# Layer 2's weight parts made anew in every pair of tiles, instead of parked in DRAM

**Profile.** The page is one execution under the profiler, slowest core; times in us unless marked ns, Lnnn a source line. Parts: engine busy times, 40 slices in busy tenths (PEclk is TensorE's granted clock), DMA queues, the critical chain, the costliest instruction groups (busy, mean ns, idle before and its releaser), DMA issues.

```text
span 833.8 us, 16168 instructions
## 1 busy us (share of the span) xinstructions
PE 825.6 (99%) x6355; PEld 687.2 (82%) x6355; DVE 381.5 (46%) x639; ACT 369.2 (44%) x677; POOL 304.7 (37%) x313
## 2 busy tenths in 40 slices
PE   8999999999999999999999999999999999999998
PEld 7998888888888888888888888888888888888886
DVE  7755255444543544542111344455444456444445
ACT  4643333343334333333443454466454456444543
POOL 6879617535453542220951310036800056100000
PEclk9999999999999999999999999999999999999999
DMA  8565334645554565551135044433464334344401
GB/s 264 180 209 135 105 96 144 206 146 172 155 164 161 161 187 179 147 155 55 38 98 187 20 156 147 152 136 111 153 226 152 133 133 164 139 152 138 146 20 75
DMA packets 65740, 118.76 MB, mean 142 GB/s; under 512 B 8161, under 2 KB 38242, under 8 KB 65666
## 3 DMA queue, kind: packets, MB, share of 16 engines
q1 hardware_dynamic: 65136, 117.54, 44.0%
q10 hardware_dynamic: 530, 0.20, 0.1%
HBM read 88.02 MB, written 21.63 MB: 131 GB/s over the span
## 4 chain that ended last, share of the span: by engine, by line
PE 95%; DVE 2%; POOL 1%; issue 1%; DMA 1%; SPq 0%; ACT 0%; DVEq 0%; POOLq 0%
PE h L1821 24%; PE acc L1849 23%; PE h L1896 20%; PE acc L1971 11%; PE pair L1971 8%; PE a_bank L1971 4%; PE pair L1738 1%; PE pair L1709 1%; PE a_bank L1652 1%; DMA arena<-in_rk 1%; PE a_bank L1751 1%; DVE xs_raw L1557 0%; POOL arena L845 0%; PE pair L1751 0%; PE a_bank L1675 0%
## 5 line engine op out<-in xcount | busy, mean ns | idle before, releaser
L1821 PE MATMUL h<-xs,win_hi 128*128 128x512 f32 (+1 forms) x636 | 173.9, 374 | 0.1
L1494 DVE TENSOR_TENSOR g_lo<-h,g_hi 128x512 fp32r<-128x512 f32 (+1 forms) x106 | 67.9, 640 | 218.7 <-ACT g_hi L1122 218.7
L1557 DVE TENSOR_TENSOR xs_raw<-xs_raw,h 128x512 f32<-128x512 f32 x120 | 79.8, 686 | 134.4 <-PE h L1896 132.6
L1821 PEld LDWEIGHTS h<-xs,win_hi 128*128 128x128 f32 x636 | 112.9, 188 | 21.2 <-issue 0.4
L1122 ACT ACTIVATE g_hi<-h 128x512 fp32r<-128x512 f32 (+1 forms) x106 | 59.2, 558 | 123.5 <-PE acc L1849 122.7
L1118 ACT ACTIVATE h<-h 128x512 f32<-128x512 f32 (+1 forms) x106 | 57.5, 543 | 101.0 <-PE h L1821 98.2
L845 POOL TENSOR_TENSOR arena<-arena 112x512 f32<-112x512 f32 x40 | 53.9, 1368 | 107.6 <-DMA arena<-in_rk 103.4
L1849 PE MATMUL acc<-g_hi,wout_hi 128*128 128x512 f32 (+1 forms) x318 | 85.0, 369 | 0.1
L1849 PE MATMUL acc<-g_lo,wout_hi 128*128 128x512 f32 (+1 forms) x318 | 84.9, 369 | 0.0
L1849 PE MATMUL acc<-g_hi,wout_lo 128*128 128x512 f32 (+1 forms) x318 | 84.9, 369 | 0.0
L1233 ACT ACTIVATE xs_raw<-h 128x512 f32<-128x512 f32 x82 | 49.1, 598 | 79.4 <-PE h L1896 77.0
(11 more groups left out here) (215 smaller groups left out, 1413.9 us busy)
## 6 DMA issues: line engine op xcount, KB each, us to landing
win_lo<-park SPq DMA_DIRECT2D x48, 384.0 KB, 3.4
park<-mid SPq DMA_DIRECT2D x43, 384.0 KB, 2.9
win_hi<-park SPq DMA_DIRECT2D x8, 1152.0 KB, 5.4
arena<-in_rk SPq DMA_DIRECT2D x46, 192.0 KB, 3.6
wout_hi<-park SPq DMA_DIRECT2D x7, 1152.0 KB, 5.4
mid<-in_wts SPq DMA_DIRECT2D x16, 384.0 KB, 7.1
win_hi<-park SPq DMA_DIRECT2D x8, 768.0 KB, 7.0
xs<-xt SPq DMA_DIRECT2D x117, 48.0 KB, 2.0
```

The source lines that it names most:

```text
L1494: dve.tensor_tensor(g_lo[:, g % 2, cols], h_cols(g), f32(g_hi[:, g % 2, cols]), ALU.subtract).then_inc(glo_done, 1)
L1557: dve.tensor_tensor(to, to, bank, op).then_inc(read, 1)
L1821: ins = pe.matmul(hb, w[:, f, kd, :], x_part(lo, par, kd)[:, c0:c1], start=i + kd == 0, stop=i == 2 and kd == KD - 1)
```

**Timings so far.**

| what | before |
|---|---|
| device time, median of 3 | 838.05 us (837.23 to 838.26) |
| the profiled execution | 835.63 us, span 833.8 us |
| TensorE matmul busy | 825.6 us (99%) |
| VectorE / ScalarE / GpSimd busy | 381.5 / 369.2 / 304.7 us |
| share of TensorE in the chain that ended last | 95% |
| parked rows written | 43 of 384 KB |
| ring rows loaded | 48 of 384 KB |
| loads of `park` into `win_hi` and `wout_hi` | 8 and 7 of 1152 KB, 8 or more of 768 KB |

**Reference program.**

```python
def _attn_ref(r, k, v, w, u):
    state = np.zeros((B, H, D, D), dtype=np.float32)
    for t in range(S):
        cur = np.einsum('bhd,bhe->bhde', u[None] * kt, vt)
        y[:, :, t] = np.einsum('bhd,bhde->bhe', rt, state + cur)
        state = w[None, :, :, None] * state + np.einsum('bhd,bhe->bhde', kt, vt)
def _moe_ref(x, w_in, w_out):      # layer 1
    h = x @ w_in
    g = h * (1.0 / (1.0 + np.exp(-1.702 * h)))
    return (g @ w_out)
def _moe2_ref(x, w_in, w_out):     # layer 2
    h = x @ w_in
    sp = np.log1p(np.exp(h))       # h itself above 20
    g = h * np.tanh(sp)
    return (g @ w_out)
```

**Patch.** The stage that parks is gone: no sums of weight blocks, high parts or low parts of layer 2 are made in tiles 1 to 4. Instead raw blocks of the weights are loaded in layer 2 for every triple (six loads) and every ring row (only the raw half). GpSimd makes the 15 sums of the next triple, ScalarE copies five rows and the ring's rows to their high parts, VectorE subtracts for the low parts, all between the steps that layer 2 already has. GpSimd's sums of x for the next pair (`wide_sums`) move to the third triple of a pair and ScalarE's `factor_hi` from the sixth factor on moves to the end of the last triple. TensorE's matmuls stay; its waits are now on the low parts made instead of on loads, row by row.

```diff
-        park = nc.dram_tensor("park", (CHUNKS, P, WIDE), F32, kind="Internal").ap()
...
             for q in range(PAIRS * TRIPLES):
                 p, j = divmod(q, TRIPLES)
...
+                elif q + 1 < PAIRS * TRIPLES:
+                    sp.wait_ge(x_ready, x_count(*divmod(q - 1, TRIPLES), len(X_CHAIN) - 1))
+                    sp.wait_ge(w_made, made_through(q, 4))
+                if j == TRIPLES - 1 and p + 1 < PAIRS:
+                    load_single(p + 1)
+                if q + 1 < PAIRS * TRIPLES:
+                    load_triple(q + 1)
...
-                if q + 2 < PAIRS * TRIPLES:
-                    sp.wait_ge(x_ready, x_count(p, j, len(X_CHAIN) - 1))
-                    load_triple(q + 2, 0, 3)
-                    load_triple(q + 2, 3, 5)
...
+            def triple_sums(q):
+
+                pool.wait_ge(w_raw_in, 96 * (q + 1))
+                n = made_before(q)
+                w, g = (lambda i: w_raw(q, i)), (lambda f, k: w_given(q, f, k))
+                place_free(q, 0)
+                combine(w(4), g(1, 0), g(1, 2), ALU.add)
+                combine(w(7), g(2, 1), g(2, 0), ALU.subtract)
+                combine(w(8), w(4), g(2, 2), ALU.add, n + 1)
...
-            for p in range(1, PAIRS):
-                wide_sums(p)
-                for r in IN_TURN[0:5]:
-                    factor_lo(p, r)
-                last_sums(p, 10, FACTORS)
-                for r in IN_TURN[5:]:
-                    factor_lo(p, r)
+            for q in range(PAIRS * TRIPLES):
+                p, j = divmod(q, TRIPLES)
+                more = p + 1 < PAIRS
+                if j == TRIPLES - 1 and more:
+                    last_sums(p + 1, 10, 13)
+                    single_sums(p + 1)
+                if q + 1 < PAIRS * TRIPLES:
+                    triple_sums(q + 1)
+                if j == TRIPLES - 1 and more:
+                    last_sums(p + 1, 13, FACTORS)
+                if j == TRIPLES - 3 and more:
+                    wide_sums(p + 1)
+                if j == TRIPLES - 2 and more:
+                    for r in IN_TURN[0:5]:
+                        factor_lo(p + 1, r)
+                if j == TRIPLES - 1 and more:
+                    for r in IN_TURN[5:]:
+                        factor_lo(p + 1, r)
...
+            def row_high(q, c):
...
+                act.activation(w_row(q, c)[:, 0:DM], w_row(q, c, triple_raw)[:, DM:WIDE], ACT.Copy).then_inc(w_hi, 1)
+
+            def ring_high(m):
...
                 y_first(q, 3, 5)
                 gate_x(q, 0, 3)
...
+                if follows:
+                    row_high(q + 1, 2)
+                    row_high(q + 1, 0)
+                    row_high(q + 1, 1)
+                for m in range(there, until - 1):
+                    ring_high(m)
                 gate_x(q, 1, 5)
...
                 gate_x(q, 5, 8)
...
+                if follows:
+                    row_high(q + 1, 3)
+                    row_high(q + 1, 4)
+                if until > there:
+                    ring_high(until - 1)
+                if more:
+                    for r in IN_TURN[6:]:
                         factor_hi(p + 1, r)
...
+            def ring_low(m):
+
+                dve.wait_ge(ring_hi, m + 1)
+                to = ring[m % RING][:, DM:WIDE]
+                dve.tensor_tensor(to, ring_raw[m % RING][:, DM:WIDE], f32(ring[m % RING][:, 0:DM]), ALU.subtract).then_inc(ring_lo, 1)
...
+            def row_low(q, c):
+
+                dve.wait_ge(w_hi, rows_before(*divmod(q, TRIPLES)) + (2, 0, 1, 3, 4).index(c) + 1)
+                dve.wait_ge(w_made, made_through(q, 4))
+                dve.tensor_tensor(w_row(q, c)[:, DM:WIDE], w_row(q, c, triple_raw)[:, DM:WIDE], f32(w_row(q, c)[:, 0:DM]), ALU.subtract).then_inc(w_lo, 1)
...
             def triple_of(q):
 
                 p, j = divmod(q, TRIPLES)
+                if q:
+                    row_low(q, 3)
+                    row_low(q, 4)
+                    if ring_through(q - 1) > (ring_through(q - 2) if q > 1 else 3):
+                        ring_low(ring_through(q - 1))
...
                 low(unit_of(q, 3))
...
+                if q + 1 < PAIRS * TRIPLES:
+                    row_low(q + 1, 2)
+                    row_low(q + 1, 0)
+                for m in range((ring_through(q - 1) if q else 3) + (2 if p and j == 0 else 1), ring_through(q)):
+                    ring_low(m)
...
                 rest_of(q, 5, x_sum, x_read)
                 low(unit_of(q, 4))
+                if q + 1 < PAIRS * TRIPLES:
+                    row_low(q + 1, 1)
                 low(unit_of(q, 5))
...
             def x_product(q, n):
 
                 (p, j), i = divmod(q, TRIPLES), X_CHAIN[n]
+                weights_there(q, i)
```

More of the change, by code:

```diff
@@ L47 @@
 TILES = NT
-PAIRS = NT // 2
+PAIRS = 3
 TRIPLES = NF // 3
@@ L211, in mlp_rwkv_program @@
         triple = [hi_1[:, 0:5 * WIDE], hi_2[:, 0:5 * WIDE]]
-        single = lo_1[:, 0:2 * WIDE]
+        triple_raw = [hi_1_raw[:, 0:5 * WIDE], hi_2_raw[:, 0:5 * WIDE]]
+        single, single_raw = lo_1[:, 0:2 * WIDE], lo_1_raw[:, 0:2 * WIDE]
         ring = [lo_1[:, (2 + e) * WIDE:(3 + e) * WIDE] for e in range(RING)]
+        ring_raw = [lo_1_raw[:, (2 + e) * WIDE:(3 + e) * WIDE] for e in range(RING)]
+        LAST = 5 * WIDE + 4 * TT
+        w_first = mid[:, (TILES - 1) * KD * TT:TILES * KD * TT]
+        w_parts = (arena[:, 17 * TT:17 * TT + DM], hi_1_raw[:, LAST:LAST + 2 * P], hi_2_raw[:, LAST:LAST + P], hi_2_raw[:, LAST + P:LAST + 2 * P])
         x_places = [[view[:, (2 * i + lo) * TT:(2 * i + lo + 1) * TT] for view, lo in ((arena_late, 0), (arena_late, 1), (arena, 1))] for i in range(8)]
@@ L303, in mlp_rwkv_program @@
         stored = sem("stored")
[L304 to L309, removed]
+        w_raw_in = sem("w_raw_in")
         single_in = sem("single_in")
-        triple_in = [sem(f"triple_in{i}") for i in range(2)]
         ring_in = [sem(f"ring_in{e}") for e in range(RING)]
+        w_made = sem("w_made")
+        w_hi = sem("w_hi")
+        w_lo = sem("w_lo")
+        ring_hi = sem("ring_hi")
+        ring_lo = sem("ring_lo")
         t_sum = sem("t_sum")
@@ L433, in unit @@
             return UNITS[tile_of(g)][g - BASE[tile_of(g)]]
[L435 to L490, removed]
@@ L492, in w_block, with w_row @@
         def w_block(row, lo, place):
             return row[:, lo * DM + place * P:lo * DM + (place + 1) * P]
+        def w_row(q, c, of=None):
+            return (of or triple)[q % 2][:, c * WIDE:(c + 1) * WIDE]
         def w_factor(q, i, lo):
-            c = [n for n in range(5) if i in BESIDE[n]][0]
-            return w_block(triple[q % 2][:, c * WIDE:(c + 1) * WIDE], lo, BESIDE[c].index(i))
+            c = [n for n in range(5) if i in ROWS[n]][0]
+            return w_block(w_row(q, c), lo, ROWS[c].index(i))
@@ new lines, in w_raw, with w_given @@
+        def w_raw(q, i):
+            c = [n for n in range(5) if i in ROWS[n]][0]
+            return w_block(w_row(q, c, triple_raw), 1, ROWS[c].index(i))
+        def w_given(q, f, k):
+            if (f, k) in ((2, 1), (2, 2)):
+                return w_raw(q, 9 if k == 1 else 2)
+            if q == 0:
+                return w_first[:, (3 * f + k) * P:(3 * f + k + 1) * P]
+            return {0: w_parts[0][:, k * P:(k + 1) * P], 1: w_parts[1][:, k % 2 * P:(k % 2 + 1) * P] if k < 2 else w_parts[2], 2: w_parts[3]}[f]
@@ L501, in x_place, with rows_before, made_before, made_through @@
+        def rows_before(p, j):
+            return (2 + 5 * TRIPLES) * p + 2 + 5 * j
+        def made_before(q):
+            p, j = divmod(q, TRIPLES)
+            return (2 + 15 * TRIPLES) * p + 2 + 15 * j
+        def made_through(q, c):
+            return made_before(q) + (4, 7, 15, 10, 15)[c]
+        def ring_index(m):
+            p, k = divmod(m, NF)
+            return LAYER_OF[p], k - 1 if k else LEFT
         def x_place(p, r):
@@ L666, in park_chunks @@
[L666 to L682, removed]
+            def load_single(p):
+                sp.dma_start(single_raw[:, DM:WIDE], wts_d[LAYER_OF[p], LEFT, :, 0, :]).then_inc(single_in, 16)
+            def load_triple(q):
+                p, j = divmod(q, TRIPLES)
+                of = wts_d[LAYER_OF[p], 3 * j:3 * j + 3, :, 0, :]
+                sp.dma_start(w_row(q, 2, triple_raw)[:, DM:DM + 2 * P], of[2, :, P:3 * P]).then_inc(w_raw_in, 16)
+                sp.dma_start(w_row(q, 2, triple_raw)[:, DM + 2 * P:DM + 3 * P], of[1, :, P:2 * P]).then_inc(w_raw_in, 16)
+                if q == 0:
+                    sp.dma_start(w_first[:, 0:DM], of[0]).then_inc(w_raw_in, 16)
+                    sp.dma_start(w_first[:, DM:2 * DM], of[1]).then_inc(w_raw_in, 16)
+                    sp.dma_start(w_first[:, 2 * DM:2 * DM + P], of[2, :, 0:P]).then_inc(w_raw_in, 32)
+                else:
+                    sp.dma_start(w_parts[1], of[1, :, 0:2 * P]).then_inc(w_raw_in, 16)
+                    sp.dma_start(w_parts[2], of[1, :, 2 * P:3 * P]).then_inc(w_raw_in, 16)
```

(169 more changed lines are left out.)

147 lines of the change are left out of this document (37 added, 110 removed).

**Estimate beforehand.** TensorE was taken to bound the kernel wherever the change acts, with removed work worth nothing. Insertions on 14 triples added about 0.5 us: 838.05 + 0.5 = 838.5 us, range 837.2 to 843.0 us.

**Outcome.** The edit cost 1.0% of the run time.

The changed kernel takes 846.95 us (median of four runs, 844.83 to 848.01) against 838.15 us for the kernel before: a ratio of 1.0102, 95% interval 1.008 to 1.0125. It is slower by about 9 us. The profiled execution, the fastest of the four, took 844.83 us, with a span of 843.0 us against 833.8 us. Times are medians of undisturbed executions unless one execution is named; one execution of a later variant took 2123.1 us, for a reason that is not known, and is left out.

The account below looks back on a forecast made before the run.

Parts of the forecast that it names:

- what the change removes is worth nothing: Tiles 1 to 4: TensorE never waited for the removed weight sums, parts and parked rows' traffic, so removal gains nothing.
- the load of the engines: Layer 2, per pair of 121 us: ScalarE busy about 86, VectorE 84, GpSimd 74 us, all under TensorE's time.
- ScalarE's rows fit their gap: Layer 2: ScalarE's five rows of about 2.6 us fit a 3.02 us gap ahead of its second gate.
- the price of an insertion: Layer 2: added work ahead of PSUM-freeing reads costs 0 to 0.1 us on each of 14 triples, about 0.5 us.
- The head of a triple: VectorE's two rows and ring row there, 1.7 us, likeliest to hold up a product, mostly hidden behind down parts.
- The rival named: Layer 2: GpSimd late at two pair changes, about 0.5 us each, plus 14 x 0.3 us: about 843 us; slower 0.38.

**Why the prediction was wrong.**

The forecast was 838.5 us, range 837.2 to 843.0; the kernel takes 846.95 us, 4 us above the top of the range.

**The main cause.** VectorE's subtractions of two SBUF tensors are held up while GpSimd works on SBUF tensors of its own. The kernel before makes the same sums of x and low parts of factors for the next pair on GpSimd, 1.3 us each; the change moved them to places where more of VectorE's subtractions, old and added, stand beside them and ahead of reads that free PSUM banks. VectorE's subtractions longer than 1 us went from 8 to 23 in layer 2, 7 of them added rows and 16 old ones. With those GpSimd operations in pairs 2 and 3 made into fills that read nothing, and every other added piece of work kept, the kernel took 836.77 us against 837.91 for the kernel before: the whole 9 us were gone. With such fills drawn out to 0.78 us each it took 836.40 us against 838.28. The Trainium skill, "SBUF — State Buffer", section "SBUF: two separate sides", states an exclusive lock for just this pair of cases. The runs agree: a VectorE subtraction went from 0.69 us to as much as 1.78 us, additions with a PSUM source stayed at 0.69 us, and beside fills by GpSimd the subtractions kept their 0.69 us.

**Right: what the change removes is worth nothing.** The prediction gave no time for the weight sums and parked rows that leave layer 1. TensorE is busy for 80.00 of 80 us there (180 to 260 us) before and after.

**Right in what it concluded, partly by luck in its numbers: the load of the engines.** It put VectorE at 84, ScalarE at 86 and GpSimd at 74 us of a pair. The first pair shows 84.64, 81.67 and 68.05 us, the second 87.38, 81.68 and 75.10 us. None is a bound. But VectorE's figure holds time that the sum did not have: over the whole span VectorE was busy for 426.5 us, and for 405.0 us with GpSimd's sums of x and low parts made into fills, so about 21 us of its busy time is being held up. That 84 and 84.64 agree is luck.

**Right: ScalarE's rows fit their gap.** The prediction placed them in a gap of 3.02 us ahead of the second gate. No wait of TensorE in layer 2 names ScalarE; only the run that moved four high parts of factors to an earlier place has them (3.78 us, twice), because ScalarE there stood behind a GpSimd sum.

**The step that failed: the price of an insertion, 0 to 0.1 us in each of 14 triples, 0.5 us in all.** It was worked out with the usual durations: 0.559 us for an added row, and 0.69 us unsaid for the subtractions already there. Both depend on what GpSimd does at the time. The kernel before showed it: the same subtraction of 128x384 has a median of 0.559 us and a longest of 2.527 us there, with three GpSimd operations beside it. For the move of GpSimd's sums and low parts the sum had no term at all. Measured, layer 2 lost about 8 us (9.2 us of span less 1.2 us at its start), not evenly: 2.5 us in pair 1, 3.9 us between the openings of pairs 2 and 3, and 1.6 us after that. At the end of the third triple two old subtractions took 3.25 us in place of 1.29 and TensorE waited 1.23 us; after a change of pair three added rows took 4.3 us in place of 1.5. The head of a triple, which the prediction called the likeliest place, brought a wait at the two changes of pair (about 0.75 us each) and at no other head; four of the six waits stand near the ends of third and fifth triples.

**The rival named was right in direction, too small, and right only in part of its mechanism.** It reached about 843 us, 4 us short, with GpSimd late at each new pair and VectorE's insertions at 0.3 us per triple. TensorE never waited for GpSimd in layer 2. With VectorE's added rows made into fills of 0.38 us, which read nothing, 842.21 us were left against 837.91 for the kernel before. So the rows account for about half, as subtractions that can be held (kept whole, they cost nothing once GpSimd's sums of x and low parts were fills), and the old subtractions for the rest. Moving GpSimd's wide sums from the third triple to the first moved the waits with them, and the time rose to 852.44 us.

**Open.** A pause of 1.4 to 1.9 us at TensorE in layer 1, called "issue", is in the changed kernel and its variants and not in the kernel before; nothing tried explains it. It cannot carry the result, as the variant at 836.77 us has it too. Only the fastest of the changed kernel's four executions was traced (844.83 us, mean granted clock 1.000); the others took 846.4 to 848.01 us at 0.998 or 0.999, and where their 2 to 3 us went is not known. The variant at 836.77 us also comes out slightly below the kernel before (ratio 0.9986, 0.9974 to 0.9998), in keeping with waits of 0.4 us and held subtractions (longest 1.72 us) that the kernel before has as well.

**What to carry to other kernels.**

Before work is moved onto VectorE or GpSimd, list which operations of each read SBUF tensors at the same time: here a 1.3 us sum of two SBUF tensors on GpSimd lengthened a subtraction of two SBUF tensors on VectorE by up to 1.1 us (0.69 to 1.78 us), so busy shares of 68% and 55% can still break a schedule. Price the insertion with the longest duration in the trace, not the median, and look at which read that frees a buffer stands behind it. Where a GpSimd operation is long, place it beside VectorE's work on PSUM (which kept its 0.69 us here), or beside slack.

**What the runs showed of the hardware beyond that.**

A long wait of TensorE can cost more than itself. In the run in which ScalarE makes four high parts of factors ahead of its second gate, TensorE waited 3.78 us at 581 us, and the windows show the granted clock below 1.00 around that wait and its twin in the next pair:

```profile
560.00:590.00 30.00, 26.22 (x109) 21.24 (x108) 18.36 (x28) 19.02 (x37) 21.16 (x27) 0.94 0.17 49
...
700.00:730.00 30.00, 26.22 (x104) 21.15 (x103) 21.87 (x30) 18.44 (x36) 22.68 (x27) 0.89 0.27 81
```

Right after the wait three matmuls took 1.48 us where three take 0.84 us elsewhere, so part of the stretch ran at the lower of the clock's two levels, 1.2 in place of 2.4 GHz:

```profile
586.17 1.48 PE L1887 MATMUL h<-wout_lo,win_hi 128*128 128x512 f32 x3
```

In the changed kernel, whose waits there are 1.3 us at most, the same windows show 1.00. The run with the wide sums in the first triple has it after shorter waits, 1.82 us at 497 us and 2.92 us at 625 us. The six matmuls behind the first, then those of the kernel before, then the window around the second:

```profile
498.82 2.46 PE L1884 MATMUL h<-arena_late,wout_hi 128*128 128x512 f32 x6 [1.82 <-DVE g_lo_raw L1534]
...
594.74 1.52 PE L1896 MATMUL h<-arena_late,wout_hi 128*128 128x512 f32 x6
...
610.00:640.00 30.00, 26.73 (x109) 21.08 (x109) 22.26 (x27) 16.20 (x31) 25.23 (x32) 0.94 0.21 68
```

Matched matmul by matmul with the kernel before, the slow stretch behind each of the two waits lost another 1.7 us, so the clock makes up about 3.4 of the 8.3 us by which its span is longer than the changed kernel's (851.3 against 843.0 us; an estimate from these two traces).
